# The first gather of a routed expert stage: its row indices from the ranks alone, and its weights' subtractions mostly on GpSimd

**Trace summary.** The page is one execution under the profiler, slowest core; times in us unless marked ns, Lnnn a source line. Parts: engine busy times, 40 slices in busy tenths (PEclk is TensorE's granted clock), DMA queues, the critical chain, the costliest instruction groups (busy, mean ns, idle before and its releaser), DMA issues.

```text
span 810.1 us, 16560 instructions
## 1 busy us (share of the span) xinstructions
PE 782.2 (97%) x5061; PEld 676.6 (84%) x5061; DVE 657.5 (81%) x1090; ACT 590.3 (73%) x1046; POOL 349.2 (43%) x321
## 2 busy tenths in 40 slices
PE   8999999999999999999999999987999999999995
PEld 6888888888888888999999999977888888888884
DVE  5777777777775999987787877756999999999972
ACT  5666766766766888866776676642899898988873
POOL 5366466465453322222222222212357765575452
PEclk9999999999999999999999999997999999999998
DMA  5667677776654320100000010055781113416930
GB/s 129 139 149 168 152 179 163 159 175 161 145 127 119 97 79 14 40 1 1 13 26 0 0 39 0 0 178 193 248 291 51 42 49 135 150 45 232 361 126 1
DMA packets 75236, 88.64 MB, mean 109 GB/s; under 512 B 34355, under 2 KB 51459, under 8 KB 75204
## 3 DMA queue, kind: packets, MB, share of 16 engines
q1 hardware_dynamic: 72004, 80.11, 35.8%
q0 software_dynamic: 3040, 8.13, 3.0%
q10 hardware_dynamic: 160, 0.00, 0.0%
HBM read 108.82 MB, written 8.18 MB: 144 GB/s over the span
## 4 chain that ended last, share of the span: by engine, by line
PE 92%; DVE 3%; issue 1%; ACT 1%; DMA 1%; POOL 1%; DVEq 0%; POOLq 0%; SPq 0%
PE ps_s L585 17%; PE ps_t L756 13%; PE ps_s L733 13%; PE ps_t L603 10%; PE ps_o L512 9%; PE ps_t L498 8%; PE ps_o L603 5%; PE ps_s L483 4%; PE ps_s L485 4%; PE ps_s L742 2%; PE ps_p L461 2%; PE ps_s L547 2%; PE ps_p L468 1%; DVE mask_st L1020 1%; PE ps_o L720 1%
## 5 line engine op out<-in xcount | busy, mean ns | idle before, releaser
L1455 POOL TENSOR_TENSOR g_lo<-num_b,g_hi 128x384 fp32r<-128x384 f32 x64 | 65.5, 1024 | 207.9 <-ACT g_hi L879 120.4
L585 PE MATMUL ps_s<-xT,win_hi 128*128 (+1 forms) x512 | 132.7, 340 | 0.0
L1025 DVE TENSOR_REDUCE row_max<-ps_s 128x1 f32<-128x768 f32 x96 | 91.0, 948 | 44.9 <-PE ps_s L485 44.8
L1287 DVE TENSOR_TENSOR w_lo<-w_raw,w_hi 128x1024 fp32r<-128x1024 f32 x76 | 124.8, 1700 | 2.4 <-ACT w_hi L936 0.8
L800 ACT ACTIVATE probs<-ps_s,exp_bias,exp_scale 128x768 f32<-128x768 f32 x96 | 95.5, 995 | 9.1 <-DVE exp_bias L1037 8.9
L585 PEld LDWEIGHTS ps_s<-xT,win_hi 128*128 128x128 f32 x512 | 92.4, 188 | 3.7 <-issue 0.3
L806 ACT ACTIVATE probsT<-ps_t 128x384 f32<-128x384 f32 x96 | 47.4, 494 | 60.2 <-PE ps_t L498 60.2
L585 PE MATMUL ps_s<-xT,win_lo 128*128 (+1 forms) x256 | 86.2, 337 | 0.0
L498 PE MATMUL ps_t<-ident,probs 128*128 128x128 f32 x576 | 80.3, 276 | 0.9 <-DVE probsT L1051 0.9
L936 ACT ACTIVATE w_hi<-w_raw 128x1024 fp32r<-128x1024 f32 x76 | 76.7, 1063 | 2.1 <-DMA w_raw<-in_moe_w_dram 2.1
L512 PE MATMUL ps_o<-probsT,v_raw 128*64 128x128 f32 x1152 | 76.3, 277 | 1.9 <-DVE probsT L1051 1.9
(11 more groups left out here) (208 smaller groups left out, 1983.4 us busy)
## 6 DMA issues: line engine op xcount, KB each, us to landing
w_raw<-in_moe_w_dram SPq DMA_DIRECT2D x152, 512.0 KB
xT<-x_st SPq DMA_DIRECT2D x32, 192.0 KB, 3.6
scale_row<-row_inverse_scratch SPq DMA_DIRECT2D x32, 191.8 KB, 3.7
win_raw<-in_moe_w_in_dram SPq DMA_DIRECT2D x16, 256.0 KB, 3.8
x_sb<-in_moe_w_out_dram SPq DMA_DIRECT2D x16, 256.0 KB, 2.7
qk_raw<-in_q_dram SPq DMA_DIRECT2D x16, 192.0 KB, 3.2
qk_raw<-in_k_dram SPq DMA_DIRECT2D x16, 192.0 KB, 3.7
v_raw<-in_v_dram SPq DMA_DIRECT2D x16, 192.0 KB, 3.2
```

What stands on the lines that cost most here:

```text
L585: mm = pe.matmul(h_bank[f % 4], a[w], xT[:, c, blocks, l, :], start=(c == 0 and n == 0), stop=(c == CD - 1 and n == 2))
L1025: dve.tensor_reduce(row_max[:, c:c + 1], ps_s[c % 2][:, :, 0:HALF], AX.XY, ALU.max).then_inc(maxed, 1)
L1287: dve.tensor_tensor(w1_lo[par][:, c, :], w1_raw[:, c, :], w1_hi[par][:, c, :].bitcast(F32), ALU.subtract).then_inc(w1_lo_made, 1)
```

**Old kernel.**

- median of 3 executions: 812.96 us (810.26 to 813.94)
- the profiled execution: 812.01 us, span 810.1 us
- TensorE busy: 782.2 us (97%)
- VectorE busy: 657.5 us (81%)
- ScalarE busy: 590.3 us (73%)
- GpSimd busy: 349.2 us (43%)
- chain that ended last: PE 92%, DVE 3%, issue 1%, DMA 1%

**Task.**

```python
logits = x @ w_gate                         # 1536 x 8
e_idx = np.argmax(logits, axis=1)
probs = np.exp(logits - logits.max(-1, keepdims=True))
probs /= probs.sum(-1, keepdims=True) + 1e-09
gate_w = probs[np.arange(N), e_idx]
eom = 1.0 / (1.0 + np.exp(-(x @ w_output_gate)))
for e in range(8):
    mask = e_idx == e
    h = np.maximum(x[mask] @ w1[e], 0.0)    # w1[e]: 512 x 1024
    out[mask] = gate_w[mask, None] * eom[mask, e, None] * (h @ w2[e])
```

**Change tried.** The row of a token within its slot is its own rank modulo 128, and it lies in slot 0 if it belongs to expert 0 with a rank under 128. Both are now worked out from the ranks alone. A product of two columns a tile (`r_first`) gives the token indices of slot 0, and GpSimd gathers these before the totals, the slot starts, the slots' experts and the full table are made. The row spread (`r_oh_row`) is made first and used for both products. The slots' experts are made before the token's slots. Of the four subtractions for slot 0's w1, GpSimd makes three and VectorE one; the load of slot 1's w1 waits for all four at once, where each part waited for its own. The filler products are 10, 16, 3 and 6 in place of 24 and 16. New tiles and semaphores that only carry these values are left out of the diff.

```diff
--- before.py
+++ after.py
...
@@ -419,8 +426,8 @@
             sp.wait_ge(slots_known, 1)
             e_next = sp.value_load(slot_expert[0:1, 1:2], min_val=0, max_val=E - 1)
             new_next = sp.value_load(slot_new[0:1, 1:2], min_val=0, max_val=1)
+            sp.wait_ge(w1_lo_made, CD)
             for c in range(CD):
-                sp.wait_ge(w1_lo_made, c + 1)
                 load_w1(e_next, c, new_next)
 
             def load_slot_w2(e, new, s):
@@ -695,13 +702,20 @@
                                r_onehot[:, t, :].unsqueeze(1).to_broadcast([P, TILES - t, E]),
                                start=False, stop=(t == TILES - 1))
             mm.then_inc(prefixed, 1)
-            keep_clock(24)
+            keep_clock(10)
+            pe.wait_ge(first_spread, 2)
             for half in range(2):
                 pe.wait_ge(spread_made, half + 1)
                 for t in range(half * TILES // 2, (half + 1) * TILES // 2):
-                    mm = pe.matmul(ps_s[0][:, 0, 0:3 * MAX_SLOTS], r_oh_row[:, t, :],
-                                   r_move[:, t, :, :].rearrange("p v s -> p (v s)"),
+                    mm = pe.matmul(ps_s[0][:, 1, 0:2], r_oh_row[:, t, :], r_first[:, t, :],
                                    start=(t == 0), stop=(t == TILES - 1))
+            mm.then_inc(first_ps, 1)
+            keep_clock(16)
+            pe.wait_ge(spreads, 2)
+            for t in range(TILES):
+                mm = pe.matmul(ps_s[0][:, 0, 0:3 * MAX_SLOTS], r_oh_row[:, t, :],
+                               r_move[:, t, :, :].rearrange("p v s -> p (v s)"),
+                               start=(t == 0), stop=(t == TILES - 1))
             mm.then_inc(table_ps, 1)
 
             def weight_table():
@@ -768,8 +782,9 @@
                     outputs(s - 1, 1 - par)
                 turn_hidden(s)
 
-            keep_clock(16)
+            keep_clock(3)
             turn_xg(0, 0)
+            keep_clock(6)
             expert_slot(0, 0, first=True)
             with pe.Fori(0, MAX_SLOTS // 2 - 1) as d:
                 for k in range(2):
@@ -1191,6 +1206,12 @@
             def over_e(ap):
                 return ap.unsqueeze(2).to_broadcast([P, TILES, E])
 
+            def lo_w1(s, par, chunks=range(CD)):
+                for c in chunks:
+                    dve.wait_ge(w1_hi_made, CD * s + c + 1)
+                    dve.tensor_tensor(w1_lo[par][:, c, :], w1_raw[:, c, :], w1_hi[par][:, c, :].bitcast(F32),
+                                      ALU.subtract).then_inc(w1_lo_made, 1)
+
             def over_slots(ap):
                 return ap.unsqueeze(2).to_broadcast([P, TILES, MAX_SLOTS])
 
@@ -1213,20 +1234,48 @@
 
             ranks = ps_o[:, 0:(TILES + 1) * E].rearrange("p (t e) -> p t e", e=E)
             dve.wait_ge(prefixed, 1)
+            link(dve.tensor_tensor(r_base[:], ranks[:, 0:TILES, :], r_onehot[:, 0:TILES, :], ALU.mult))
+            link(dve.tensor_reduce(r_own[:], r_base[:], AX.X, ALU.add))
+            link(dve.tensor_copy(r_owni[:], r_own[:]))
+            link(dve.tensor_single_scalar(r_rowi[:], r_owni[:], P - 1, ALU.bitwise_and))
+
+            def spread_rows(half):
+
+                tiles = slice(half * TILES // 2, (half + 1) * TILES // 2)
+                dve.tensor_tensor(r_oh_row[:, tiles, :], iota_row[:].unsqueeze(1).to_broadcast([P, TILES // 2, P]),
+                                  r_rowi[:, tiles].unsqueeze(2).to_broadcast([P, TILES // 2, P]),
+                                  ALU.is_equal).then_inc(spread_made, 1)
+
+            spread_rows(0)
+            link(dve.scalar_tensor_tensor(out=r_flag[:], in0=r_own[:], scalar=float(P), in1=r_onehot[:, 0:TILES, 0],
+                                          op0=ALU.is_lt, op1=ALU.mult))
+            dve.tensor_tensor(r_first[:, :, 0], r_flag[:], tok_sixth[:], ALU.mult).then_inc(first_spread, 1)
+            dve.tensor_tensor(r_first[:, :, 1], r_flag[:], tok_rest[:], ALU.mult).then_inc(first_spread, 1)
+            spread_rows(1)
+
             link(dve.tensor_tensor(r_cmp[:], ranks[:, TILES, :].unsqueeze(2).to_broadcast([P, E, TILES]),
                                    iota_tile[:].unsqueeze(1).to_broadcast([P, E, TILES]), ALU.is_gt))
+            dve.wait_ge(first_ps, 1)
+            first = ps_s[0][:, 1, 0:2]
+            link(dve.tensor_copy(first_rest[:], first[:, 1:2]))
+            dve.scalar_tensor_tensor(out=idx_first[:], in0=first[:, 0:1], scalar=float(QT), in1=first_rest[:],
+                                     op0=ALU.mult, op1=ALU.add).then_inc(first_made, 1)
+
             link(dve.tensor_reduce(r_ntile[:], r_cmp[:], AX.X, ALU.add))
-
             link(dve.scalar_tensor_tensor(out=r_fan[:], in0=r_ntile[:].unsqueeze(1).to_broadcast([P, E + 1, E]), scalar=1.0,
                                           in1=before8[:], op0=ALU.add, op1=ALU.mult))
             link(dve.tensor_reduce(r_start[:], r_fan[:], AX.X, ALU.add))
-            link(dve.scalar_tensor_tensor(out=r_base[:], in0=r_start[:, 0:E].unsqueeze(1).to_broadcast([P, TILES, E]),
-                                          scalar=float(P), in1=ranks[:, 0:TILES, :], op0=ALU.mult, op1=ALU.add))
-            link(dve.tensor_tensor(r_base[:], r_base[:], r_onehot[:, 0:TILES, :], ALU.mult))
-            link(dve.tensor_reduce(r_pos[:], r_base[:], AX.X, ALU.add))
-            link(dve.tensor_copy(r_posi[:], r_pos[:]))
-            link(dve.tensor_single_scalar(r_sloti[:], r_posi[:], 7, ALU.logical_shift_right))
-            link(dve.tensor_single_scalar(r_rowi[:], r_posi[:], P - 1, ALU.bitwise_and))
+            link(dve.tensor_tensor(r_scmp[:], iota_slot[:].unsqueeze(2).to_broadcast([P, MAX_SLOTS, E]),
+                                   r_start[:, 1:E + 1].unsqueeze(1).to_broadcast([P, MAX_SLOTS, E]), ALU.is_ge))
+            link(dve.tensor_reduce(r_sexp[:], r_scmp[:], AX.X, ALU.add))
+            link(dve.tensor_scalar(slot_expert[:], r_sexp[:], float(E - 1), None, ALU.min))
+            dve.tensor_tensor(slot_new[:, 1:MAX_SLOTS], slot_expert[:, 1:MAX_SLOTS],
+                              slot_expert[:, 0:MAX_SLOTS - 1], ALU.not_equal).then_inc(slots_known, 1)
+            link(dve.tensor_tensor(r_base[:], r_onehot[:, 0:TILES, :],
+                                   r_start[:, 0:E].unsqueeze(1).to_broadcast([P, TILES, E]), ALU.mult))
+            link(dve.tensor_reduce(r_at[:], r_base[:], AX.X, ALU.add))
+            link(dve.tensor_single_scalar(r_block[:], r_owni[:], 7, ALU.logical_shift_right))
+            link(dve.tensor_tensor(r_sloti[:], r_block[:], r_at[:], ALU.add))
 
             link(dve.tensor_tensor(r_move[:, :, 2, :], iota_slot[:].unsqueeze(1).to_broadcast([P, TILES, MAX_SLOTS]),
                                    over_slots(r_sloti[:]), ALU.is_equal))
@@ -1234,19 +1283,7 @@
                               ALU.mult).then_inc(spreads, 1)
             dve.tensor_tensor(r_move[:, :, 1, :], r_move[:, :, 2, :], over_slots(tok_rest[:]),
                               ALU.mult).then_inc(spreads, 1)
-            dve.wait_ge(spreads, 2)
-            for half in range(2):
-                tiles = slice(half * TILES // 2, (half + 1) * TILES // 2)
-                dve.tensor_tensor(r_oh_row[:, tiles, :], iota_row[:].unsqueeze(1).to_broadcast([P, TILES // 2, P]),
-                                  r_rowi[:, tiles].unsqueeze(2).to_broadcast([P, TILES // 2, P]),
-                                  ALU.is_equal).then_inc(spread_made, 1)
-
-            link(dve.tensor_tensor(r_scmp[:], iota_slot[:].unsqueeze(2).to_broadcast([P, MAX_SLOTS, E]),
-                                   r_start[:, 1:E + 1].unsqueeze(1).to_broadcast([P, MAX_SLOTS, E]), ALU.is_ge))
-            link(dve.tensor_reduce(r_sexp[:], r_scmp[:], AX.X, ALU.add))
-            link(dve.tensor_scalar(slot_expert[:], r_sexp[:], float(E - 1), None, ALU.min))
-            dve.tensor_tensor(slot_new[:, 1:MAX_SLOTS], slot_expert[:, 1:MAX_SLOTS],
-                              slot_expert[:, 0:MAX_SLOTS - 1], ALU.not_equal).then_inc(slots_known, 1)
+            lo_w1(0, 0, (CD - 1,))
 
             dve.wait_ge(table_ps, 1)
             table = ps_s[0][:, 0, 0:3 * MAX_SLOTS].rearrange("p (v s) -> p v s", v=3)
@@ -1281,12 +1318,6 @@
                 dve.tensor_reduce(slot_weight[:], table_ps_w[:, 0:3 * MAX_SLOTS].rearrange("p (v s) -> p s v", v=3), AX.X,
                                   ALU.add).then_inc(weights_made, 1)
 
-            def lo_w1(s, par, chunks=range(CD)):
-                for c in chunks:
-                    dve.wait_ge(w1_hi_made, CD * s + c + 1)
-                    dve.tensor_tensor(w1_lo[par][:, c, :], w1_raw[:, c, :], w1_hi[par][:, c, :].bitcast(F32),
-                                      ALU.subtract).then_inc(w1_lo_made, 1)
-
             def lo_w2(s, par):
 
                 for c in range(CD - 1):
@@ -1317,7 +1348,6 @@
                 lo_hidden(s, 0)
                 lo_hidden(s, 1)
 
-            lo_w1(0, 0)
             lo_xg(0)
             slot_weights()
```

(25 more changed lines are left out.)

**Effect.** Change in run time: +0.56%.

The changed kernel is slower: 817.04 us median of 7 runs (815.91 to 819.64), against 812.96 us (810.26 to 814.65) for the kernel before on the same chip. The ratio is 1.0056, 95% interval 1.0041 to 1.007. Its profiled execution took 815.91 us with a span of 814.1 us, 4.0 us over the span before.

What follows compares the result with a forecast made beforehand. The prediction took the serial routing chain that TensorE waits for as the bound. Slot 1 starting 4.7 us earlier, with the rest only shifting, gave 813.0 - 4.7 = 808.3 us, range 805.2 to 812.0.

Steps and rivals of the forecast that it cites:

- the sum: Whole kernel: 813.0 us less 4.7 us for slot 1's earlier start gives 808.3 us; what follows only shifts.
- 14 of 24 filler products: Ahead of the first gather: these no longer delay it; the ten left end at 551 to 552.4 us.
- slot 1 start 4.7 us earlier: At slot 1's products: they start about 4.7 us earlier, limited by VectorE's weight parts and slot 1's subtractions.
- 553.2 predicted: Routing before the first gather: the indices come near 553.2 us instead of 556.55.
- 559.9 predicted: Gather of slot 0's rows: with the same 6.7 us from indices to landing, rows land near 559.9, 3.4 us earlier.
- 562.0 predicted: Slot 0's products on TensorE: they start near 562.0 us, 3.9 us earlier, with table and rows nearly tied.
- GpSimd's first two subtractions end near 552 us and don't hold the gather: GpSimd before the first gather: two subtractions at 2.77 us each end near 552 and don't delay it.
- slot 1 limited by VectorE's weight parts and subtractions: At slot 1: VectorE's weight parts and slot 1's subtractions, 4.62 us for four, set its start.
- a further 2 us: Slot 0's products: they also save 2 us if the clock stays high through the shorter gaps.
- The strongest way to the other side: Routing into slot 1: GpSimd slows VectorE, slot 1's weights load later, clock stays low: about 815 us; slower by over 0.5%: 0.06.

**Why the prediction was wrong.**

The main cause of the measured loss is a pair of small edits beside the routing. With the four subtractions back on VectorE and the load of slot 1's w1 started part by part, the new routing took 808.5 us, a ratio of 0.9945. With both edits in, it took 817.0 us, a ratio of 1.0056. The late load is the larger of the two: the load by parts alone gave back 4.5 us (812.5 us), the subtractions alone 2.4 us (814.7 us). The changed kernel was not timed side by side with these; by the ratios to the kernel before, the two are 3.9 and 2.3 us.

- **The routing's gain was near the sum, its path was not the predicted one.** The prediction took totals, table and 14 of 24 filler products out of what the first gather waits for, had slot 1 start 4.7 us earlier and summed to 808.3 us. The new routing without the two edits took 808.5 us. There the row indices stood at 553.04 us (553.2 predicted) and the gather landed after 4.0 us, at 558.1 (559.9 predicted). But slot 0's products started only at 562.80 us (562.0 predicted): they waited for VectorE, which had its four subtractions and the table to do first. The clock did not stay high in that kernel. It was 0.64 under the first of slot 0's products, and twelve of them took 4.63 us, against 4.95 before. Slot 1 started at 572.15 us, 3.4 us earlier than before. By medians on one chip the gain was 3.6 us (808.5 against 812.1), by the ratio 0.55%; that the time came within 0.2 us of the sum is partly luck.
- **The step that failed first was that GpSimd's first two subtractions end near 552 us and don't hold the gather.** They ended at 551.16 us, but they held VectorE, which makes the gather's indices. Two VectorE instructions of 0.26 and 0.25 us took 2.38 and 2.40 us beside them, and one of 0.18 us took 3.23 us beside the third. The indices stood at 555.65 us and not at 553.2, and the slots' experts 5.7 us later than without GpSimd's work (560.5 us, against 554.8). The prediction priced GpSimd's time and not what it shuts out. Slot 0's products came at 567.04 us, where 562.0 were predicted and 565.86 were measured before: its rows had landed at 560.6 us, but TensorE turned them only behind the slot-table products, at 564.03, and six filler products ended 0.6 us after the rows were split. With the load by parts, these three subtractions cost 4.0 us (812.5 against 808.5 us). The subtractions and the gated load, put into the kernel before with its old routing, gave 815.0 us, a ratio of 1.0035.
- The Trainium skill, page "SBUF — State Buffer", section "Who interferes with whom", says that VectorE and GpSimd share one pair of SBUF ports that one instruction holds to its end, and that a VectorE instruction with two SBUF inputs contends with a GpSimd instruction that reads SBUF. By that rule the traces agree for r_onehot and r_shift. With GpSimd's subtractions cut into four pieces, each such instruction had 0.5 us on top, the length of a piece at most, while a reduction and an instruction with one input in PSUM kept 0.25 us. The page also lists cast and tensor_scalar among those that can contend, under conditions on their operands. The traces agree for the cast of the ranks (0.53 us instead of 0.17 beside the pieces) and for slot_expert; that slot_expert waited through three pieces (2.95 us) is shown by the run and explained by no run.
- **The load of slot 1's w1 was left out of the sum.** The prediction named it only in its sentence on the other side. It had slot 1 limited by VectorE's weight parts and subtractions. But the load now waited for the last of four subtractions, and VectorE's came at the end of the routing. It was issued 18.6 us after the routing's start instead of 12.9, and its last part landed 8.16 us after its own issue. With no GpSimd work but the same wait for all four it was still 15.3 us, and the kernel took 814.7 us; by parts it was 12.8 us and 808.5 us. That wait is worth 6.2 us there and about 4 with GpSimd's subtractions in (4.5 us by the medians, 3.9 by the ratios). Much of its price is the clock: with this wait and no GpSimd work slot 1 started 29.8 us after the routing's start, against 30.1 in the kernel before, but its first 24 products took 8.41 us at a granted clock of 0.50, instead of 5.72.
- **The clock was high in slot 0, but not because the gaps were shorter, and it fell again at slot 1.** The prediction left open a further 2 us if the clock stayed high through shorter gaps. TensorE stood still for 3.74 us ahead of the slot-table products, against 3.55 us ahead of the turn before, and the granted clock was 0.54 from 564 to 567 us. Filler products and the turn ran in that stretch, and slot 0's products at 1.00 behind it. At slot 1 the clock fell: in ScalarE's program slot 1's last high parts stand ahead of slot 0's second activation. These high parts waited 1.45 and 0.83 us for the late load, TensorE stood still for 1.60 us behind them, and the granted clock went from 1.00 to 0.70. Slot 1's first 24 products took 7.28 us instead of 5.72. With seven filler products in that gap the clock stayed at 1.00, the products took 5.72 us and the kernel 815.9 us, against 817.0 with overlapping intervals.
- **The sum that was missing.** Of 4.0 us more in the span, 1.6 us are the later start of slot 1, and 2.4 us are behind it, of which the filler products gave back 1.6. The strongest way to the other side, with GpSimd's stalls, the late load and the low clock at about 815 us, was the mechanism that happened; the kernel took 817.0 us. Its chance of 0.06 was far too low for something of which two of three parts could be read off the diff: SyncE's new wait for all four parts, and GpSimd's work beside a chain of small VectorE instructions.
- **The filler products were on the path.** The prediction counted their removal as a gain. In the kernel before, 14 in place of 24 gave 810.8 us, a ratio of 0.998.

What two further runs showed: VectorE is what slots 0 and 1 wait for once the load is early. With the routing change alone, one subtraction put into VectorE's 1.47 us wait for the first-slot products gave 807.2 us (ratio 0.9931), and one more in its 1.38 us wait for the last store 806.4 us (ratio 0.9934). Slot 1 came 2.3 and then another 0.6 us earlier in the profiles; in time neither step is clear of the noise.

**What to carry to other kernels.**

Work moved to an engine that stands idle is not free if it reads the same memory as the engine it relieves: three subtractions of 2.35 us on GpSimd, each 1.15 us on VectorE, cost 4.0 us net with the load by parts, because they came beside a chain of short VectorE instructions that waited for them. When a wait for one part is made into a wait for all parts, follow the transfer behind it to whatever needs it next, and then to what stands behind that in the program of the engine that waits for it. A prediction that sums one chain should also ask which second chain is now the longest; here it was the next slot's weights, not this slot's rows.

**What the hardware showed beyond that.**

- A VectorE instruction that has to wait for GpSimd is shown as a long instruction and not as an idle engine: 0.26 us became 2.38. Comparing the duration of one instruction across two kernels finds it; the table of waits doesn't.
- Cutting GpSimd's work into pieces shortened the waits at r_onehot and r_shift from 2.1 to 0.5 us but let more instructions meet one, and made GpSimd's first two subtractions last 6.28 us instead of 4.68. In time it gained nothing that can be told apart (ratio 1.004 against 1.0056).
- slot_expert, recorded as starting at 557.07 us, waited for a GpSimd subtraction recorded as starting at 557.90, and with pieces it waited for three of them. Without the subtraction, and with the same gather issue beside it, it took 0.17 us.
- The low clock at slot 1 came after TensorE had been idle for 1.60 us and then 0.80 us; with 7 filler products in the first of these gaps (0.60 us of it left idle) it stayed at 1.00. Just before slot 0's products TensorE was idle for 2.62 us with the routing change alone, and the clock was 0.64 under them; with the load of slot 1's w1 gated as well it was idle for 2.33 us, and the clock was 1.00.
